# Another order of TensorE's jobs in a kernel of attention, mixing and experts, and GpSimd's division written as a broadcast product

**Profiler page.** One profiled execution on the slowest core, in us unless ns is written; L12 is line 12 of the kernel. 1 busy time (PEld: TensorE's weight loads), 2 busy tenths in 40 slices (PEclk: granted clock), 3 DMA queues, 4 the chain that ended last, 5 costly groups with the idle time before them and its releaser, 6 DMA issues.

```text
span 1162.2 us, 23110 instructions
## 1 busy us (share of the span) xinstructions
PE 1085.3 (93%) x8518; PEld 914.8 (79%) x8519; DVE 800.9 (69%) x1697; ACT 606.2 (52%) x1177; POOL 551.6 (47%) x607
## 2 busy tenths in 40 slices
PE   5889999999999899989999999997899999999996
PEld 3778999888888788978899898894676777777774
DVE  5999999999999999979999999106222222222211
ACT  3668777778887777757787777510011111111110
POOL 1537667666765676755686676512211111111111
PEclk9889999899999899979999999987799999999998
DMA  6821000201110300000000000191141814411110
GB/s 141 258 66 24 8 1 8 55 22 35 28 29 2 76 21 15 1 7 9 15 2 1 15 1 8 33 383 55 46 174 40 310 38 180 169 46 36 35 36 4
DMA packets 81683, 70.82 MB, mean 61 GB/s; under 512 B 61935, under 2 KB 61935, under 8 KB 81586
## 3 DMA queue, kind: packets, MB, share of 16 engines
q1 hardware_dynamic: 77586, 58.26, 16.1%
q0 software_dynamic: 4000, 11.28, 2.9%
HBM read 60.08 MB, written 11.27 MB: 61 GB/s over the span
## 4 chain that ended last, share of the span: by engine, by line
PE 72%; DVE 11%; ACT 5%; SPq 4%; issue 4%; POOL 2%; DMA 1%; ACTq 0%; POOLq 0%; DVEq 0%
PE PM L1105 14%; PE SIX L1229 14%; PE PM L1236 11%; PE PM L1102 10%; PE SIX L1064 6%; DVE BIG L857 5%; DVE BIG L848 5%; PE SIX L1034 5%; PE SIX L1049 4%; PE PM L1137 2%; PE SIX L1236 2%; PE PM L1120 1%; SPq L437 1%; SPq L425 1%; SPq L436 1%
## 5 line engine op out<-in xcount | busy, mean ns | idle before, releaser
L848 DVE MAX8 BIG<-BIG 128x8 f32<-128x576 f32 x576 | 404.1, 741 | 17.5 <-ACT BIG L664 17.5
L857 DVE MATCH_REPLACE8 BIG<-BIG 128x576 f32<-128x576 f32 x432 | 316.1, 736 | 0.0
L1105 PE MATMUL PM<-XM,WMIX 128*128 128x128 f32 (+3 forms) x1728 | 225.5, 287 | 10.6 <-ACT XROW L735 7.7
L1105 PEld LDWEIGHTS PM<-XM,WMIX 128*128 128x128 f32 x1728 | 212.8, 195 | 16.8 <-ACT XROW L735 8.0
L983 DVE TENSOR_SCALAR WMIX<-SIX 128x512 f32<-128x512 f32 x22 | 15.2, 692 | 238.3 <-PE SIX L1229 238.3
L518 POOL TENSOR_TENSOR P<-BIG,P 128x576 f32<-128x576 f32 x96 | 133.8, 1415 | 41.3 <-ACT P L652 40.5
L1102 PE MATMUL PM<-KSQ,WMIX 128*128 128x128 f32 (+3 forms) x1152 | 149.0, 286 | 3.2 <-ACT BIG L713 3.2
L1102 PEld LDWEIGHTS PM<-KSQ,WMIX 128*128 128x128 f32 x1152 | 141.2, 194 | 7.1 <-issue 3.6
L1236 PE MATMUL PM<-BIG,WMIX 128*128 x288 | 126.6, 592 | 0.0
L625 POOL DMA_INDIRECT out<-WMIX,RT x25 | 25.0, 1001 | 201.1 <-ACT WMIX L803 142.7
L664 ACT ACTIVATE BIG<-SIX 128x1152 f32<-128x1152 f32 x72 | 81.2, 1128 | 47.5 <-PE SIX L1034 43.1
(11 more groups left out here) (139 smaller groups left out, 1460.5 us busy)
## 6 DMA issues: line engine op xcount, KB each, us to landing
BIG<-in_moe_w SPq DMA_DIRECT2D x16, 2048.0 KB, 12.8
x_rows<-XROW SPq DMA_DIRECT2D x24, 192.0 KB, 2.1
BIG<-in_k SPq DMA_DIRECT2D x32, 128.0 KB, 2.4
BIG<-in_q SPq DMA_DIRECT2D x32, 128.0 KB, 2.5
BIG<-in_v SPq DMA_DIRECT2D x32, 128.0 KB, 2.4
WMIX<-in_moe_w_k SPq DMA_DIRECT2D x1, 2048.0 KB, 8.9
WMIX<-in_moe_w_v SPq DMA_DIRECT2D x1, 2048.0 KB, 15.5
WMIX<-in_moe_w_r SPq DMA_DIRECT2D x1, 1024.0 KB, 10.9
```

Of the source, the lines that this page charges most:

```text
L848: nc.vector.max(TOP[:, n % 2, t, 8 * r:8 * r + 8], src[:, t, :]).then_inc(top, 1)
L857: nc.vector.match_replace(WK[:, t, :], TOP[:, n % 2, t, 8 * r:8 * r + 8], src[:, t, :], NEG).then_inc(top, 1)
L1105: last = nc.tensor.matmul(o, (wk if kind == "k" else wr)[:, c, f * 128:(f + 1) * 128], XM[:, at % 2, "kr".index(kind), c, 0:n], start=(c = ...
```

**Starting point.**

- device time, median of 3 runs: 1159.68 us (1159.44 to 1162.5)
- the profiled execution: its own time, its span: 1164.1 us, 1162.2 us
- TensorE (PE) busy: 1085.3 us, 93%
- VectorE (DVE) busy: 800.9 us, 69%
- ScalarE (ACT) busy: 606.2 us, 52%
- GpSimd (POOL) busy: 551.6 us, 47%
- mean granted clock of TensorE: 0.952

**Reference program.**

```python
# attention: batch 4, 8 heads, 576 tokens, head size 64
scores = q @ k.T / sqrt(64)
mask = scores >= (32nd largest score of the row)
attn = softmax(where(mask, scores, -1e9)); x = attn @ v        # heads joined: 4 x 576 x 512
# mixing: x_prev is x moved by one token
xk = mu_k * x + (1 - mu_k) * x_prev ; xr = mu_r * x + (1 - mu_r) * x_prev
x1 = sigmoid(xr @ w_r) * (maximum(xk @ w_k, 0) ** 2 @ w_v)      # w_k 512x1024, w_v 1024x512, w_r 512x512
# experts: 8 of 512 -> 1024 -> 512, one per token
logits = x1 @ w_gate ; local_gate = sigmoid(x1 @ w_local)
e = argmax(logits) where local_gate < 0.5, else the expert of the token before
out = softmax(logits)[e] * (maximum(x1 @ w1[e], 0) @ w2[e])
```

**Patch.** Four things are edited. In `schedule`, after a short job (K, Q, T, l, g) the next one is a long one (k, r, v) where one is available; a block's logits stand ahead of its rows for all blocks and not for the last alone; and no `v` job of a batch starts while an `l` or `g` job of an earlier batch is left. GpSimd's division of weights becomes a `tensor_tensor` product with the reciprocal broadcast along the row. And a block's tokens are now found from `ORDER` and `CUTS`, as a list of runs; with the values given, every block gets one run, with the same tokens as before, so that the loops over runs go round once.

```diff
+CUTS = [[1, 1, 1, 1, 1]] + [[1, 1, 1, 2] for _ in range(B - 2)] + [[1, 1, 1, 1, 1]]
...
+def tokens_of(order, chunks):
+
+    seen = set(order[:order.index(chunks[-1]) + 1])
+    old = set(order[:order.index(chunks[0])])
+    there = [t for t in range(S) if {t // 128, max(t - 1, 0) // 128} <= seen and not {t // 128, max(t - 1, 0) // 128} <= old]
+    first = [t for t in there if t - 1 not in there]
+    return [(t0, next(t for t in range(t0, S + 1) if t not in there) - t0) for t0 in first]
...
-    if _b == 0:
-        _cuts = [(0, 128, 0), (513, 576, 4), (128, 256, 1), (256, 384, 2), (384, 513, 3)]
-    elif _b < B - 1:
-        _cuts = [(0, 128, 0), (128, 256, 1), (256, 384, 2), (384, 576, 4)]
-    else:
-        _cuts = [(513, 576, 4), (0, 128, 0), (128, 256, 1), (256, 384, 2), (384, 513, 3)]
-    BLOCKS += [(_b, _t0, _t1 - _t0, _b * CPB + _c) for _t0, _t1, _c in _cuts]
+    _at = 0
+    for _n in CUTS[_b]:
+        _chunks = ORDER[_b][_at:_at + _n]
+        _runs = tokens_of(ORDER[_b], _chunks)
+        BLOCKS.append((_b, _runs, sum(n for _, n in _runs), _b * CPB + _chunks[-1]))
+        _at += _n
...
-        todo += rows + logits if i < NBLK - 1 else logits + rows
+        todo += logits + rows
...
         if kind == "v":
+
+            if any(j[0] in "lg" and BLOCKS[j[1] if j[0] == "l" else j[2]][0] < BLOCKS[at][0] for j in todo):
+                return False
             return all(squared.get((at, y), k) < k for y in range(packed(at, FC)[1]))
...
                 if started is None:
                     can = [j for j in todo if available(j, k, place)]
-                    job = next((j for j in can if j[0] not in "KQT" or k >= needed(j[1])), next(iter(can), None))
+                    can = [j for j in can if j[0] not in "KQT" or k >= needed(j[1])] or can
+
+                    job = next((j for j in can if order[-1][0] in "krv" or j[0] in "krv"), next(iter(can), None))
                     if job is None:
...
             def divide(n):
 
                 wait(pool, rc_done, n + 1)
-                nc.gpsimd.tensor_scalar(P[n % 3][:, 1, :], P[n % 3][:, 1, :], RD[:, n % 2, 1:2], None, ALU.mult).then_inc(scaled[1], 1)
+                nc.gpsimd.tensor_tensor(P[n % 3][:, 1:2, :], P[n % 3][:, 1:2, :],
+                                        RD[:, n % 2, 1:2].unsqueeze(2).to_broadcast([128, 1, S]), ALU.mult).then_inc(scaled[1], 1)
...
-                x1 = X1T[:, ds[0]:ds[-1] + 1, t0:t0 + n]
                 wait(pool, job_out, j + 1)
                 wait(pool, sig_done, count_to("r", last_job("r", i)))
-                nc.gpsimd.tensor_tensor(x1, x1, SG[:, ds[0]:ds[-1] + 1, 0:n], ALU.mult).then_inc(x1_done, 1)
+                for t0, at, n in runs_of(i):
+                    x1 = X1T[:, ds[0]:ds[-1] + 1, t0:t0 + n]
+                    last = nc.gpsimd.tensor_tensor(x1, x1, SG[:, ds[0]:ds[-1] + 1, at:at + n], ALU.mult)
+                last.then_inc(x1_done, 1)
```

More of the change, by code:

```diff
@@ L80, in logits_of, with runs_of @@
     b = BLOCKS[i][0]
-    last = [max(j for j, (b_, t0, n, _) in enumerate(BLOCKS) if b_ == b and t0 < (f + 1) * RC and t0 + n > f * RC) for f in range(CH)]
+    last = [max(j for j, (b_, runs, _, _) in enumerate(BLOCKS) if b_ == b and any(t0 < (f + 1) * RC and t0 + n > f * RC for t0, n in runs))
+            for f in range(CH)]
     return [f for f in range(CH) if last[f] == i]
 def steps_of(i, c):
-    b, t0, n, _ = BLOCKS[i]
+    b, runs, _, _ = BLOCKS[i]
     return max(k for k, (b_, h, p) in enumerate(STEPS) if b_ == b and (p == c if h < FULL else p == c // 2)
-               and 128 * h < t0 + n and t0 <= min(128 * (h + 1), S))
+               and any(128 * h < t0 + n and t0 <= min(128 * (h + 1), S) for t0, n in runs))
+def runs_of(i):
+    runs, at = [], 0
+    for t0, n in BLOCKS[i][1]:
+        runs.append((t0, at, n))
+        at += n
+    return runs
 def parts_of(job):
@@ L522, in divide @@
                 wait(pool, rc_done, n + 1)
-                nc.gpsimd.tensor_scalar(P[n % 3][:, 1, :], P[n % 3][:, 1, :], RD[:, n % 2, 1:2], None, ALU.mult).then_inc(scaled[1], 1)
+                nc.gpsimd.tensor_tensor(P[n % 3][:, 1:2, :], P[n % 3][:, 1:2, :],
+                                        RD[:, n % 2, 1:2].unsqueeze(2).to_broadcast([128, 1, S]), ALU.mult).then_inc(scaled[1], 1)
             def difference(i, c):
                 u = MIX_PLACE[i, c]
-                b, t0, n, _ = BLOCKS[i]
+                b = BLOCKS[i][0]
                 wait(pool, o_ready, steps_of(i, c) + 1)
-                nc.gpsimd.tensor_tensor(DX[:, u % 2, 0:n], XT[:, b % 2, c, 1 + t0:1 + t0 + n], XT[:, b % 2, c, t0:t0 + n], ALU.subtract).then_inc(dx_done, 1)
+                for t0, at, n in runs_of(i):
+                    last = nc.gpsimd.tensor_tensor(DX[:, u % 2, at:at + n], XT[:, b % 2, c, 1 + t0:1 + t0 + n], XT[:, b % 2, c, t0:t0 + n], ALU.subtract)
+                last.then_inc(dx_done, 1)
             def add_mix(i, c):
                 u = MIX_PLACE[i, c]
-                b, t0, n, _ = BLOCKS[i]
+                b = BLOCKS[i][0]
                 for w in range(2):
@@ L539, in add_mix @@
                         wait(pool, job_done, last_job("kr"[w], i - 2) + 1)
-                    nc.gpsimd.tensor_tensor(XM[:, i % 2, w, c, 0:n], MT[:, u % 2, w, 0:n], XT[:, b % 2, c, t0:t0 + n], ALU.add).then_inc(mix_done, 1)
+                    for t0, at, n in runs_of(i):
+                        last = nc.gpsimd.tensor_tensor(XM[:, i % 2, w, c, at:at + n], MT[:, u % 2, w, at:at + n], XT[:, b % 2, c, t0:t0 + n], ALU.add)
+                    last.then_inc(mix_done, 1)
             def squares(j):
@@ L560, in gate @@
                 _, i, _ = JOBS[j]
-                _, t0, n, _ = BLOCKS[i]
                 ds = slices_of(JOBS[j])
-                x1 = X1T[:, ds[0]:ds[-1] + 1, t0:t0 + n]
                 wait(pool, job_out, j + 1)
                 wait(pool, sig_done, count_to("r", last_job("r", i)))
-                nc.gpsimd.tensor_tensor(x1, x1, SG[:, ds[0]:ds[-1] + 1, 0:n], ALU.mult).then_inc(x1_done, 1)
+                for t0, at, n in runs_of(i):
+                    x1 = X1T[:, ds[0]:ds[-1] + 1, t0:t0 + n]
+                    last = nc.gpsimd.tensor_tensor(x1, x1, SG[:, ds[0]:ds[-1] + 1, at:at + n], ALU.mult)
+                last.then_inc(x1_done, 1)
             def products(k, place):
@@ L718, in job_evict @@
                 elif kind in "krv":
-                    _, t0, n, _ = BLOCKS[at]
+                    n = BLOCKS[at][2]
                     fs = slices_of(JOBS[j])
@@ L730, in job_evict @@
                             act.wait_ge(init_out, 16)
-                        nc.scalar.activation(X1T[:, fs[0]:fs[-1] + 1, t0:t0 + n], got, ACT.Copy).then_inc(job_out, 1)
+                        for t0, first, m in runs_of(at):
+                            last = nc.scalar.activation(X1T[:, fs[0]:fs[-1] + 1, t0:t0 + m], got[:, :, first:first + m], ACT.Copy)
+                        last.then_inc(job_out, 1)
                 elif kind == "g":
@@ L1086, in job_part @@
                 elif kind in "krv":
-                    b, t0, n, _ = BLOCKS[at]
+                    n = BLOCKS[at][2]
                     fs = slices_of(JOBS[j])
```

**Estimate beforehand.** VectorE was taken to set the pace to 730 us, TensorE from 730 to 788 us. The terms 4 + 4 + 1.5 = 9.5 us gave about 1150 us, range 1142 to 1160.

**Outcome.** New time over old: 0.9975, so close to no change.

| | before | changed |
|---|---|---|
| device time, median of 20 runs | 1160.01 us (1158.24 to 1165.13) | 1157.31 us (1156.20 to 1159.67) |
| ratio, 95% interval | | 0.9975 (0.9966 to 0.9983) |
| the profiled execution: its own time, its span | 1164.1 us, 1162.2 us | 1156.75 us, 1154.9 us |
| mean granted clock of TensorE | 0.952 | 0.959 |
| GpSimd (POOL) busy | 551.6 us | 510.2 us |

The kernel became 2.7 us faster, 0.25%. The two profiled spans differ by 7.3 us, so they don't stand for the two medians: the profiled execution of before took 4.1 us more than its median, that of the changed kernel 0.6 us less.

The account below looks back on a forecast made before the run.

Parts of the forecast that it names:

- Some 4 us from VectorE's stall near 504 us: Before 730 us: with long jobs between short ones, most of VectorE's 5.0 us wait goes, about 4 us.
- The forecast's own way to a slower kernel: Evictions pushed to worse places, 5 us stalls at two other steps, tail packed worse: about 1165 us; chance of slower 0.12.
- 4 us from TensorE's waits between 730 us and the routing: From 730 to 788 us: TensorE's waits, slow matmuls and slowed work behind total about 7 us, of which 4 are taken.
- The wait for the gating: TensorE's next wait after the long job behind logits, 2.12 us, counted within the about 7 us from 730 to 788 us.
- 1 to 2 us from more long work ahead of 730 us: Up to three shorts no longer end a place with room unused, so more long work is done before 730: 1 to 2 us.
- the experts' stage: The experts' part of the kernel was claimed to stay as it is, with no gain counted.
- GpSimd's product: GpSimd's product lies off the path while VectorE never waits for it; nothing counted, shorter or longer.

Follow-up runs that it names:

- Apart alone: Kernel before with only short jobs kept apart by long ones, and no v job ahead of an earlier batch's l and g; 0.9945 (0.9927 to 0.9962).

**Why the forecast had the direction right and more than three times the size.**

The forecast was 9.5 us less, to 1150 us with a range of 1142 to 1160 us. Measured were 2.7 us less: 1160.01 us before and 1157.31 us after, ratio 0.9975 (0.9966 to 0.9983).

**The main cause.** Ahead of VectorE's last MAX8, where the forecast looked for 4 us, the change gains nothing against an ordinary execution: it removes the one wait of VectorE, which was 3.2 us there, and brings 3.3 us of waits at other steps. The gain comes from the stretch between the last MAX8 and the routing, where TensorE sets the pace and long jobs no longer stand and wait behind short ones: 5.1 us. In the routing, which the forecast left out, 3.0 us are lost, at a lower granted clock than before. The table sets an ordinary execution of the kernel before (1159.22 us) beside the changed one (1156.75 us) and the long execution (1164.1 us) that the forecast was read from; each piece is worked out from the starts of the instructions that bound it:

| piece, us | before, long | before, ordinary | changed | ordinary to changed |
|---|---|---|---|---|
| start to the last MAX8 | 728.4 | 723.6 | 723.6 | 0.0 |
| to the last product with v | 23.0 | 23.1 | 18.8 | -4.3 |
| to the first routing instruction | 37.5 | 37.5 | 36.7 | -0.8 |
| routing | 33.8 | 33.7 | 36.7 | +3.0 |
| experts to the end | 339.5 | 339.5 | 339.1 | -0.4 |
| span | 1162.2 | 1157.4 | 1154.9 | -2.5 |

The sum, 2.5 us, is close to the difference of the medians. The second profile of the changed kernel has the same 55.5 us from the last MAX8 to the routing and 36.6 us of routing. The order of the jobs is enough for the 5.1 us, without GpSimd's new product: with the old division, the stretch took 55.3 us when the jobs were kept apart behind slot 70 alone, and 54.7 us when they were kept apart everywhere. But not every build shows them. With the old division put back into the changed kernel it took 59.7 us, as TensorE came 5.6 us late out of a spell at a clock of 0.52; with idle products put into the routing of the changed kernel it took 60.2 us, with a clock of 0.89 from 715 to 747 us (1.00 without).

**Some 4 us from VectorE's stall near 504 us: the step that failed.** The forecast took VectorE's one wait of 5.0 us, behind short jobs in a row and a spell at the lower clock, as a cost of every execution, and counted most of it as gain. Two things were wrong with that. The first is its size. The same kernel profiled again showed 3.2 us, with the same 2.86 us wait of TensorE in front of it: the 24 matmuls behind that wait took 4.39 us and not 5.49 us, as the spell at the lower clock lay otherwise. (The place was misread too: the wait ends at 521.68 us, behind transposes of keys and queries, and not behind the logits and rows at 499 us.) By the last MAX8 the two executions of one kernel were 4.8 us apart: VectorE waited for 6.7 us in the long one and for 3.2 us in the other, was busy for 709.7 and 707.9 us, and began its first MAX8 at 11.8 and 12.4 us. The warning stood in the table of before: the profiled execution took 1164.1 us, with a median of 1159.68 us. The Trainium skill, page "TensorE: Matmul & The Clock Gate", Part 1, says that the monitor behind the clock is free-running and does not start anew with a kernel, and that one kernel therefore measures differently from run to run. The two profiles agree in so far as the same matmuls took 4.39 and 5.49 us; what moved the spell they don't show.

The second is what the removal brings. In the changed kernel this wait is gone, and VectorE waits elsewhere for as long, 3.3 us in all (3.4 us in the second profile). The step from 308.98 us on takes 11.5 us and not 9.8 us, with the last of these waits:

```profile
95.19 0.17 DVE L899 RECIPROCAL RD<-DEN 128x2 f32<-128x2 f32 x1 [1.37 <-ACT DEN L720]
...
308.30 0.76 DVE L881 MAX8 BIG<-BIG 128x8 f32<-128x576 f32 x1 [0.30 <-ACT BIG L695]
...
314.20 0.17 DVE L899 RECIPROCAL RD<-DEN 128x2 f32<-128x2 f32 x1 [1.64 <-ACT DEN L720]
```

Ahead of the last two stands a wait of TensorE, at transposes of keys:

```profile
303.59 1.12 PE L1116 MATMUL PM<-C,BIG 128*128 128x128 f32 x4 [2.85 <-ACT BIG L744]
```

The forecast's own way to a slower kernel, new stalls of 5 us at two other steps, came true in kind, with 1.4 us at one step and 0.3 and 1.6 us around another.

Even a stall that is gone for good need not help: with the jobs kept apart around it alone, VectorE in the profiled execution ended 3.5 us sooner (720.1 us) than in the ordinary execution of before, and the last product with v stood at the same 746.7 us. That version's time was 0.9978 (0.9960 to 0.9997) of before, with executions from 1153.1 to 1161.3 us, so a part of the stall's removal may show in other executions; how much stays open.

**4 us from TensorE's waits between 730 us and the routing: right in mechanism, and in the size where the clock stayed up.** The wait of 2.66 us behind the logits and the slow matmuls behind it went, as forecast; the two pieces up to the routing are 5.1 us shorter. With the jobs kept apart behind slot 70 alone the same stretch was 5.2 us shorter, and the kernel took 0.9936 (0.9918 to 0.9954) of before. The wait for the gating, which the forecast listed in the same sum, stayed at 2.07 us: the order of the jobs still puts logits there, which wait for that gating.

**1 to 2 us from more long work ahead of 730 us: wrong.** The forecast thought that three short jobs had ended a place with its room unused, and that long work would now fill it. None moved: the schedule leaves the same work behind slot 71, 39.0 us by its own assumed costs, with the old order and the new.

**The routing: not in the sum.** The forecast named only the experts' stage, which did stay as it was (339.5 and 339.1 us). The routing grew from 33.7 us to 36.7 and 36.6 us in the two profiles of the changed kernel. The instructions are the same; their second set of 24 products on the chain took 5.33 us and not 3.36 us. Kernel before, and then changed:

```profile
814.09 3.36 PE L1203 MATMUL SIX<-WMIX 96*128 96x50 f32 x24 [1.08 <-DVE ROWF L957]
```

```profile
805.24 5.33 PE L1236 MATMUL SIX<-WMIX 96*128 96x50 f32 x24 [0.46 <-DVE ROWF L990]
```

Over the routing of the ordinary execution of before, and then over that of the changed kernel:

```profile
784.00:818.00 34.00, 26.18 (x117) 16.06 (x118) 22.79 (x46) 0.48 (x2) 10.45 (x9) 0.65 0.07 20
```

```profile
779.00:816.00 37.00, 29.30 (x117) 19.00 (x118) 22.79 (x46) 0.36 (x1) 10.57 (x9) 0.59 0.07 19
```

VectorE is busy for the same 22.79 us, TensorE for 3 us more at a granted clock of 0.59 instead of 0.65. That places the loss on TensorE's slower matmuls. The change of order doesn't bring it by itself. With the old division put back into the changed kernel the routing took 33.9 us, and with the jobs kept apart in slots 48 to 52 alone it took 35.7 us, though its jobs behind slot 52 are those of the kernel before, in the same order. The same 24 products in these two:

```profile
808.24 3.51 PE L1235 MATMUL SIX<-WMIX 96*128 96x50 f32 x24 [1.17 <-DVE ROWF L989]
```

```profile
809.86 5.33 PE L1213 MATMUL SIX<-WMIX 96*128 96x50 f32 x24 [0.62 <-DVE ROWF L967]
```

Over all versions profiled it took from 33.4 to 36.7 us. What decides where the lower clock falls in it stays open: with idle products put into the waits of the routing the clock was 0.65 and the routing took 35.5 us, within that range, and the kernel wasn't faster (0.9977, 0.9959 to 0.9994).

**GpSimd's product: nothing counted, as lying off the path.** It fell from 1.73 to 1.15 us. Alone it gave 0.9991 (0.9970 to 1.0012), which excludes neither zero nor the whole gain; taken out of the changed kernel it left 0.9988 (0.9977 to 1.0000). It isn't wholly off the path: TensorE's wait of 2.66 us at 738.27 us is for an eviction by ScalarE, ScalarE waited for GpSimd's differences of tokens, and these stood behind the product. The profile's chain has it there (start, us; before, and then with the product alone changed):

```profile
734.94 1.51 POOL P L523
```

```profile
734.56 1.10 POOL P L523
```

But the wait fell to 2.53 us only, as the differences then waited 0.43 us for ScalarE, and the stretch from the last MAX8 to the routing took 60.6 us where it had taken 60.5 us. How much the product is worth in other executions isn't settled more closely.

**The parts don't add.** Apart alone was 0.9945 (0.9927 to 0.9962), the logits in front alone 0.9928 (0.9909 to 0.9947), both together with the old division 0.9988 (0.9977 to 1.0000), with the new one 0.9975. In the profile of both with the old division TensorE ran from 650 to 664 us at a clock of 0.52 and came out late; neither half has so long a spell in these slots. Which order brings which spell was only observed, not predicted; that stays open.

**What to carry to other kernels.**

Before a stall in a profile is counted as gain, compare the profiled execution's own time with the median: where it lies above, some of its stalls belong to that execution and not to the kernel, and the profile of a second execution shows which. Follow the path to the next place where another engine sets the pace: time won by VectorE counted only as far as TensorE had its own work done. And look for what the removal brings elsewhere: here 3.2 us of waits went and 3.3 us came. An edit whose worth is a few microseconds in a thousand is priced best in the stretch where it acts (here 5.1 and 5.2 us of a stretch of 60.6 us), in more than one build, as the granted clock falls otherwise from one build to the next and can take the whole of it back.

**What the runs showed of the hardware.**

- One kernel, two executions: 1162.2 and 1157.4 us of span, the whole 4.8 us ahead of the last MAX8, and every piece behind it within 0.1 us. At the stall TensorE's wait was the same 2.86 us, and the 24 matmuls behind it took 5.49 and 4.39 us; the spell at the lower clock (1.2 GHz, half of full speed) lay otherwise.
- Two builds with the same jobs in the same order, which differ in GpSimd's product: one ran from 650 to 664 us at a granted clock of 0.52, the other at 1.00, and the first came out of it 5.6 us late.
- GpSimd, 128x576 float32: a product with a scalar per partition took 1.73 us, the same product with the scalar broadcast as a second operand 1.15 us, a subtraction of two full tiles 1.42 us. The Trainium skill, page "GPSIMD Engine Reference", section 3.1, lays the cost of `tensor_tensor` per element on reading its two inputs in turn at the read port. The measurement differs for the form with the scalar, which has one full input and was the dearest of the three, and it decides; why the broadcast operand is cheaper than a full one (1.15 against 1.42 us) isn't shown.
- Some versions have separate clusters of times: 1154.0 to 1154.8 us and 1159.8 to 1163.0 us with GpSimd's product alone changed (3 and 9 executions), 1150.1 to 1151.6 us and 1153.7 to 1157.4 us with the jobs kept apart from slot 70 on (6 and 5).
